# Scaling and combining the next block's x on VectorE, with the stores of the rows split from their gates

## The diff under test

In blocks, the scaling, the four combinations and the seven low parts of the next block's x go from GpSimd to VectorE, spread over the steps: one scaling in steps 2 to 5, the first combination in step 5, three in step 6, low parts in step 7 and behind the last product. GpSimd keeps the scatter of ids. The logits are spread as (5, 5, 5, 5, 4, 4, 4, 0) over the steps. ScalarE copies two quarters of x2 in step 0 and two in step 1, where it copied four in step 0. The rows are stored without their gate column, which has its own tile (gcol) and its own store; SyncE no longer waits for the landing of the rows before it goes on to the next load of x. In the first block weight set 5 is made before set 4, and sets are made later against their use. In attention the order of loads and sets at the start is changed, the twelve loads for the first x are spread over four steps, and GpSimd makes the low part of q before it waits for the next k and q. RANK only renumbers the counts of semaphores for the exchanged sets.

```diff
@@ -60,10 +60,13 @@
...
 RESIDENT = (1, 5)
-LOGITS_AT = (2, 2, 6, 6, 6, 5, 5, 0)
+LOGITS_AT = (5, 5, 5, 5, 4, 4, 4, 0)
 LAST_LOGITS_AT = (4, 4, 8, 8, 8, 0, 0, 0)
...
 STAGED = (3, 4, 3, 4)
+UNIT_AT = {2: 5, 3: 4, 5: 6, 6: 7}
+SUMS_AT = {1: 5, 2: 4, 4: 6, 5: 7}
+RANK = (0, 1, 2, 3, 5, 4, 6, 7)
 STORED = (0, 1, 2, 3, 4, 6, 7)
...
@@ -609,8 +612,8 @@
...
                     sp.wait_ge(lists, 32 + 32 * BQ)
-                    for k in range(DC):
-                        load_x0(k)
+                if late_step(b, c) in (0, 1, 2, 3):
+                    load_x0(late_step(b, c))
                 if at_end(b) and c < AHEAD - 1:
@@ -664,14 +667,14 @@
...
             load_w3(5)
+            load_w3(6)
             store_unit(sp, m, 0)
-            load_w3(6)
+            load_w3(7)
             stored(sp, m, 0)
             load_unit(sp, m, t, 2)
-            store_unit(sp, m, 1)
-            load_w3(7)
             load_v(0, 1)
             load_kq(1)
+            store_unit(sp, m, 1)
             stored(sp, m, 1)
@@ -684,32 +687,33 @@
...
             def x0_scaled(k):
-                pool.wait_ge(m["x_in"], 192)
+                pool.wait_ge(m["x_in"], 48 * k + 48)
                 pool.tensor_tensor(raw0[k], raw0[k], rec0[k], ALU.mult).then_inc(x0_norm, 1)
...
                 more = not (at_end(b) and c == DC - 1)
+                if before(b, c, 1):
+                    q_low(pool, p - 1, 1)
                 if more:
                     pool.wait_ge(kq_in[1 - u], 16 * (2 * b + (c + 1) // 2 + 1))
-                if before(b, c, 1):
-                    q_low(pool, p - 1, 1)
+                    pool.sem_inc(kq_seen, 1)
                 for g in range(NPG):
...
                 late = late_step(b, c)
-                if late in (1, 2, 3, 4):
-                    x0_scaled(late - 1)
-                if late == 5:
+                if late in (2, 3, 4, 5):
+                    x0_scaled(late - 2)
+                if late == 6:
                     pool.wait_ge(x0_norm, DC)
                     combine_t3(pool, m, x0)
-                if late == 6:
+                if late == 7:
                     combine_t1(pool, m, x0, 0)
-                if late == 7:
+                if late == 8:
                     combine_t2(pool, m, x0, 0)
-                if late == 8:
+                if late == 9:
                     combine_t4(pool, m, x0, 0)
-                for n in {8: (B11,), 9: (T1,), 10: (T2,), 11: (B21, B22, T3, T4)}.get(late, ()):
+                for n in {8: (B11,), 9: (T1,), 10: (T2, B21), 11: (B22, T3, T4)}.get(late, ()):
                     x_low(pool, m, x0, 0, n)
@@ -821,8 +825,8 @@
...
                 w34_high(j)
-                if j in (0, 1, 3, 5):
-                    unit_high(act, m, (0, 1, 3, 5).index(j))
+                if j in (1, 2, 4, 5):
+                    unit_high(act, m, (1, 2, 4, 5).index(j))
 
@@ -883,13 +887,12 @@
...
                 w3_piece_low(1, k)
-            unit_sums(dve, m, 0)
             for j in range(OPEN):
...
                 w34_low(j)
-                if j in (1, 3, 5):
-                    unit_sums(dve, m, (0, 1, 3, 5).index(j))
+                if j in (1, 2, 4, 5):
+                    unit_sums(dve, m, (1, 2, 4, 5).index(j))
 
...
@@ -1253,15 +1256,16 @@
...
 
-            def rows_landed(i):
-                sp.wait_ge(rows_out, 16 * BQ * i + 16 * BQ)
-                sp.sem_inc(x2_free, 1)
-
-            def store_block(i):
-                sp.wait_ge(gates_done, i + 1)
+            def store_rows_of(i):
                 for q in range(BQ):
                     sp.wait_ge(x2_sb, BQ * i + q + 1)
-                    sp.dma_start(m["rows"][ds(i * BT + q * P, P), :], x2[:, q]).then_inc(rows_out, 16)
+                    sp.dma_start(m["rows"][ds(i * BT + q * P, P), 0:DM], x2[:, q, 0:DM]).then_inc(rows_out, 16)
+
+            def store_gates(i):
+                sp.wait_ge(gates_done, i + 1)
+                sp.dma_start(m["rows"][ds(i * BT, BT), DM:XW].rearrange("(q p) n -> p (q n)", p=P), m["gcol"][:],
+                             allow_slow_non_contiguous=True
+                             ).then_inc(gate_out, 16)
 
@@ -1269,26 +1273,31 @@
...
             sp.sem_inc(w_here, 16 * CPE)
+            sp.sem_inc(rows_out, 16)
+            sp.sem_inc(gate_out, 16)
 
...
                 load_x(sp, m, 1)
+                load_rec(sp, m, 1, 0, rin[:, 0], r_in[0])
+                load_rec(sp, m, 1, 1, rin[:, 1], r_in[1])
                 sp.wait_ge(p_mm[3], 1)
                 load_unit(sp, m, t, 4)
-                for c in range(DC):
-                    if c >= 2:
-                        sp.wait_ge(x_norm, DC + c - 1)
+                for c in range(2, DC):
+                    sp.wait_ge(x_norm, DC + c - 1)
                     load_rec(sp, m, 1, c, rin[:, c % 2], r_in[c % 2])
-                sp.wait_ge(m["rec_done"], B)
-                store_rec(sp, m, B - 1)
                 sp.wait_ge(p_mm[3], 3)
+                sp.wait_ge(m["wc_hi"], NP * RANK[4] + 1)
+                sp.wait_ge(m["wc_sum"], 4 * RANK[4] + 1)
                 load_unit(sp, m, t, 6)
-                sp.dma_start(m["wgrows"], t["w_gateT"].to_broadcast([P, E * DM])).then_inc(wg_in, 16)
-                store_unit(sp, m, 4)
                 sp.wait_ge(p_mm[3], 4)
...
                 load_unit(sp, m, t, 7)
+                sp.wait_ge(m["rec_done"], B)
+                store_rec(sp, m, B - 1)
+                store_unit(sp, m, 4)
+                sp.dma_start(m["wgrows"], t["w_gateT"].to_broadcast([P, E * DM])).then_inc(wg_in, 16)
                 sp.wait_ge(m["rec_out"], 16 * B + 16)
@@ -1309,32 +1318,33 @@
...
                 slot_after(i, 4, 0)
+                store_rows_of(i - 1)
                 if more:
-                    for c in range(2, DC):
-                        sp.wait_ge(x_norm, DC * i + DC + c - 1)
-                        load_rec(sp, m, i + 1, c, rin[:, c % 2], r_in[c % 2])
+                    sp.wait_ge(x_norm, DC * i + DC + 1)
+                    load_rec(sp, m, i + 1, 2, rin[:, 0], r_in[0])
                 slot_after(i, 6, 2)
+                if more:
+                    sp.wait_ge(x_norm, DC * i + DC + 2)
+                    load_rec(sp, m, i + 1, 3, rin[:, 1], r_in[1])
                 slot_after(i, 7, 3)
...
                     slot_after(i, 0, 4)
+                    slot_after(i, 2, 6)
+                    store_gates(i - 1)
+                    slot_after(i, 3, 7)
                 else:
...
                     load_weights(1)
-                if more:
-                    slot_after(i, 2, 6)
-                store_block(i - 1)
-                if more:
-                    slot_after(i, 3, 7)
-                rows_landed(i - 1)
-                if not more:
+                    store_gates(i - 1)
                     for c in range(2, CPE):
...
                         load_weights(c)
+                    store_rows_of(i)
                     sp.wait_ge(lg_mm, BQ)
...
                     load(CPE)
-                    store_block(i)
+                    store_gates(i)
 
...
@@ -1390,20 +1401,6 @@
...
         def _(pool):
-            def x_prepared(i):
-                pool.wait_ge(x_in, 64 * i + 192)
-                for c in range(DC):
-                    pool.wait_ge(r_in[c % 2], 64 * i + 32 * (c // 2) - 32)
-                    pool.tensor_tensor(raw[c], raw[c], rin[:, c % 2].rearrange("p (t n) -> p t n", t=2), ALU.mult
-                                       ).then_inc(x_norm, 1)
-                pool.wait_ge(x_norm, DC * i + DC)
-                combine_t3(pool, m, xst)
-                combine_t1(pool, m, xst, i)
-                combine_t2(pool, m, xst, i)
-                combine_t4(pool, m, xst, i)
-                for n in range(NP):
-                    x_low(pool, m, xst, i, n)
-
             def scatter_ids(i):
@@ -1414,9 +1411,7 @@
...
             pool.sem_inc(lists_free, 1)
-            x_prepared(1)
             with pool.Fori(1, NB - 1) as i:
-                x_prepared(i + 1)
                 scatter_ids(i - 1)
...
@@ -1565,7 +1563,8 @@
...
                 if q == 0:
-                    act.wait_ge(x2_free, i + 1)
+                    act.wait_ge(lg_done, BQ * E * i + 2)
+                act.wait_ge(rows_out, 16 * BQ * i + 16)
                 act.copy(x2[:, q, 0:DM], x2_ps[q][:]).then_inc(x2_sb, 1)
@@ -1581,28 +1580,30 @@
...
                         evict_u2(act, m, i, j)
-                    if j == 0 and has_before(i):
-                        for q in range(BQ):
-                            evict_x2(i - 1, q)
+                    if j < 2 and has_before(i):
+                        evict_x2(i - 1, 2 * j)
+                        evict_x2(i - 1, 2 * j + 1)
                     if j == (5 if not more else 7) and has_before(i):
...
                         high(i, j - 1)
-                    if not has_before(i) and 2 <= j < 6:
-                        if j == 3:
+                    if not has_before(i) and j in UNIT_AT:
```

(93 more changed lines are left out.)

## The program it belongs to

```python
def phi(x):                                   # attention, 8 x 8 heads, 576 rows, 64 -> 128 features
    proj = np.einsum('bhsd,df->bhsf', x, w_phi)
    proj = proj - np.max(np.abs(proj), axis=-1, keepdims=True)
    return np.concatenate([np.exp(proj), np.exp(-proj)], axis=-1)
q_p, k_p = phi(q), phi(k)
kv = np.einsum('bhsf,bhsd->bhfd', k_p, v)
z = np.sum(k_p, axis=2)
num = np.einsum('bhsf,bhfd->bhsd', q_p, kv)
den = np.einsum('bhsf,bhf->bhs', q_p, z)[..., None] + 1e-06
x = (num / den)                               # turned to 4608 tokens x 512

x = ((x @ w1) * (x @ w2)) @ w3 @ w_out        # 512 -> 1024 -> 1024 -> 512

logits = x @ w_gate                           # 8 experts, one per token
expert_idx = np.argmax(logits, axis=1)
probs = np.exp(logits - logits.max(-1, keepdims=True))
probs /= probs.sum(-1, keepdims=True) + 1e-09
gate_w = probs[np.arange(N), expert_idx]
for e in range(E):
    mask = expert_idx == e
    h = np.maximum(x[mask] @ w1_e[e], 0.0)    # 512 -> 1024
    out[mask] = gate_w[mask, None] * (h @ w2_e[e])
```

## Baseline

| | before |
|---|---|
| median of three runs | 1520.55 us |
| profiled execution, its own time | 1507.97 us |
| span in the profile | 1506.3 us |
| TensorE products busy | 1441.4 us (96%) |
| TensorE weight load busy | 1302.9 us (86%) |
| VectorE busy | 1114.8 us (74%) |
| ScalarE busy | 766.5 us (51%) |
| GpSimd busy | 649.4 us (43%) |
| DMA moved | 281.24 MB, mean 187 GB/s |

### Its profile

One profiled execution on the slowest core, in us unless ns is written; L12 is line 12 of the kernel. 1 busy time (PEld: TensorE's weight loads), 2 busy tenths in 40 slices (PEclk: granted clock), 3 DMA queues, 4 the chain that ended last, 5 costly groups with the idle time before them and its releaser, 6 DMA issues. The chain is left out here.

```text
span 1506.3 us, 34046 instructions
## 1 busy us (share of the span) xinstructions
PE 1441.4 (96%) x9252; PEld 1302.9 (86%) x9253; DVE 1114.8 (74%) x2287; ACT 766.5 (51%) x1812; POOL 649.4 (43%) x770
## 2 busy tenths in 40 slices
PE   9999999999979999989989998999999999999998
PEld 7899999999978988888978888898788877888887
DVE  6678888878858696777868696885877777777553
ACT  5678878778834322223232322224566666666552
POOL 6666767588833523333232443412333333333332
PEclk9999999999999999999999999999999999999999
DMA  7664444533738759686777769675777777775432
GB/s 264 244 157 105 103 111 104 156 99 98 245 96 290 251 177 246 166 218 173 249 135 241 188 237 213 196 198 153 213 214 226 234 234 224 234 237 179 153 136 72
DMA packets 133151, 281.24 MB, mean 187 GB/s; under 512 B 54384, under 2 KB 83824, under 8 KB 128866
## 3 DMA queue, kind: packets, MB, share of 16 engines
q1 hardware_dynamic: 125506, 260.31, 59.4%
q0 software_dynamic: 7584, 20.17, 3.9%
HBM read 217.24 MB, written 64.23 MB: 187 GB/s over the span
## 5 line engine op out<-in xcount | busy, mean ns | idle before, releaser
L196 PE MATMUL bank<-big,xs 128*128 (+1 forms) x2100 | 482.6, 391 | 8.9 <-DVE big L869 3.9
L196 PEld LDWEIGHTS bank<-big,xs 128*128 128x128 f32 x2100 | 393.7, 188 | 94.3 <-issue 5.8
L196 PEld LDWEIGHTS bank<-xs,big 128*128 128x128 f32 x3024 | 373.5, 193 | 46.3 <-ACT evict L385 12.2
L196 PE MATMUL bank<-xs,big 128*128 128x256 f32 x3024 | 380.4, 285 | 33.9 <-ACT evict L385 10.5
L196 PE MATMUL bank<-big 128*128 128x512 f32 (+1 forms) x1632 | 337.3, 349 | 12.1 <-POOL big L560 7.1
L196 PEld LDWEIGHTS bank<-big 128*128 128x128 f32 (+1 forms) x1632 | 251.0, 165 | 45.6 <-DVE big L1758 7.8
L385 ACT COPY evict<-bank 128x256 f32<-128x256 f32 x72 | 27.2, 378 | 240.4 <-PE bank L196 240.4
L982 PE MATMUL bank<-bigf 128*128 128x66 f32 (+1 forms) x1152 | 148.2, 269 | 0.4 <-ACT bigf L766 0.3
L452 POOL TENSOR_TENSOR xs<-arena,xs 128x512 fp32r<-128x512 f32 x56 | 77.0, 1404 | 162.1 <-ACT xs L446 162.1
L982 PEld LDWEIGHTS bank<-bigf 128*128 128x128 f32 x1152 | 142.4, 191 | 1.2 <-ACT bigf L766 0.6
L766 ACT ACTIVATE bigf<-arena 128x256 f32<-128x256 f32 (+1 forms) x320 | 110.3, 398 | 52.3 <-DVE arena L910 46.1
(11 more groups left out here) (227 smaller groups left out, 1857.1 us busy)
## 6 DMA issues: line engine op xcount, KB each, us to landing
big<-w_scratch SPq DMA_DIRECT2D x51, 1792.0 KB, 8.0
arena<-we SPq DMA_DIRECT2D x32, 1024.0 KB, 5.9
arena<-h_scratch SPq DMA_DIRECT2D x148, 128.0 KB
kqraw<-kq SPq DMA_DIRECT2D x32, 576.0 KB, 3.8
h_scratch<-xsf SPq DMA_DIRECT2D x36, 512.0 KB
w_scratch<-big SPq DMA_DIRECT2D x7, 1792.0 KB, 8.3
rows_scratch<-arena SPq DMA_DIRECT2D x36, 256.5 KB, 6.4
xT_scratch<-arena SPq DMA_DIRECT2D x32, 288.0 KB
```

The lines of the kernel that those rows point to most:

```text
L196: ins = nc.tensor.matmul(out, left[a], right[b], start=first and n == 0, stop=last and n == 2, **more)
```

## On the chip

Slower: a run takes 2.6% more time than it did.

The changed kernel took 1555.35 us (median of four runs, 1552.87 to 1556.2) against 1519.2 us before: a ratio of 1.0256 (95% interval 1.0204 to 1.0308), slower by 2.6%, where 1487 us was forecast. The four executions of the kernel before took 1505.4 to 1520.7 us.

What follows compares the result with a forecast made beforehand. TensorE, busy for 96% of the span, was taken as the bound, so only its waits could be won. Savings of 21 + 3 + 4 = 28 us off the profiled 1508 gave 1480, set to 1487 us; range 1468 to 1508.

Steps and rivals of the forecast that it cites:

- 21 of the 29 us: Block stage: TensorE's waits for ScalarE's eviction, w_scratch loads and VectorE's low parts and sums come to 29 us; 21 saved.
- late attention: TensorE waits 4.4 us for GpSimd's low part of q, held by kq behind twelve x loads; new order saves 4.
- the seam between attention and blocks: Set 5 first removes an 8 us loss; low parts of sets 4, 6 and 7 give back 5; net 3 saved.
- most of it fits: Block steps: VectorE's fifteen added operations, 10 us a block, and five logits, 3.1 us, mostly fit TensorE's 8.1 us steps.
- The strongest way to a slower time: Blocks: reciprocal rows or late casts hold in-order VectorE, its sums stall TensorE 5 us or more a block; 1540 us.
- GpSimd's drag on VectorE: Blocks: beside GpSimd's 1.3 us operations VectorE's grow from 0.68 to 1.48 and 0.42 to 1.51 us; this ends.
- the 8 us: Seam: VectorE sits 7.81 us on a weight load, TensorE stands 6.69, then 42 products take 6.71 instead of 5.20.

## Looking back

### Why the prediction was wrong

The prediction counted 21 of the 29 us for which TensorE waits in the blocks as saved, 4 us in late attention and, net, 3 us at the seam between attention and blocks. It forecast 28 us of gain; the kernel became 36 us slower, 1555.4 us against 1519.2.

**What made it slower.** The main cause lies at VectorE's six returns to the top of its block loop. At each it stood before its second sum, up to 14.2 us and 58.9 us in all, TensorE waited 67.9 us in all for that sum, and five packets of the instruction queue came with each return. That they bring the loop's code again is how I read it; the view names neither their engine nor what they hold. The change lengthened the loop's body from 253 to 284 instructions and moved its start from place 684 of the program to 702. Instruction packets rose from 29 to 59. Neither the work nor its order is to blame: the changed kernel moved by 21 instructions, with nothing else altered, took 1472.1 us, with 29 packets; the kernel before with mere satisfied waits in the loop, to 284 instructions, took 1577.3 us with 59 packets. From the last operation of the loop's first pass to that of its seventh the changed kernel took 465.6 us (559.99 to 1025.55), and 385.9 us when moved by 21 instructions. These 80 us in six returns are nearly all of the 83 us between the two.

**Length and place.** Bodies of 284 were slow from places 684, 702 and 830 and fast from 723; one of 281 was fast from 679 (1480.6 us) and slow from 693 (1555.6 us). The packets hold 8.1 KB (0.48 MB / 59). My estimate of borders every 128 or 64 places rests on these six runs alone. By it a body of at most 257 instructions would be fast from any place; those of 253 and 238 were fast, and none between 253 and 281 was run. At one return VectorE stood 7.50 us before its first sum (3.53 in the kernel moved by 21 instructions) and 7.64 us before its second (1.09 there), and three instruction packets landed meanwhile.

**Why VectorE stands so long stays open.** It is tempting to blame the load of x, which the change issues some 8 us earlier: 0.9 us ahead of the last operation of a pass (713.40 against 714.29 us), where the kernel before issued it 7.8 us behind that operation (639.98 against 632.16). The runs speak against it. The longest stand, 14.2 us, had 12 GB/s of DMA traffic beside it from 800 to 810 us, where the run's mean is 181, and no instruction packet landed between those times. And the kernel before with a longer body, whose x load still waited for the stores, lost 73 us in the same way. Neither the traffic nor the load's time was varied alone.

**The step that failed** is the one that put the fifteen operations into VectorE's loop at no cost but their own time ("most of it fits"). The strongest way to a slower time fails with it, and so does the range: I let VectorE be late only by its operations and by data, and forecast 1540 us for that. I never asked whether a loop of more instructions costs anything by itself. At the place where this one lay it cost 80 us.

**VectorE's work: right.** I expected the fifteen operations, 10 us a block, to fit, and GpSimd's drag on VectorE to end. With the body shortened to 238 instructions and all the work in it, the kernel took 1476.3 us and VectorE's busy time grew by 7 us in all; the elementwise product of 256 columns fell from 730 to 418 ns on average, and was back at 780 ns with the x work back on GpSimd. Moving the x work to VectorE is worth 10 to 14 us (1486.4 us with it on GpSimd; with it on VectorE and no instruction packets in the blocks 1476.3 us in the shortened body and 1472.1 us in the moved one).

**The 21 us in the blocks: right in size, partly wrong in cause.** I expected them from two things: ScalarE's four copies of x2 split over two steps, and a load of x that no longer waits behind the stores of the rows. Undoing the early stores and waiting for their landing again cost 1.4% (ratio 0.9942 against 0.9807), with 14.9 us of waits for weight sets: the load of x and the sets were indeed in each other's way. But splitting the four copies brought nothing that could be measured (0.9826 with all four in step 0). What had held ScalarE was the wait on the landed rows before the copies, 16.2 us in seven waits of the kernel before.

**Late attention: right, and too small.** I expected 4 us from making the low part of q before the wait for k and q. Undone together with the spreading of the x loads, it cost 0.8% (1490.0 us, 0.9888 against 0.9807) and the end of attention came 10.7 us later. Part of this lies at the start, where the same order saves TensorE a wait of 2.6 us; the two changes were not undone apart.

**The seam: the 8 us went, and more came back than I took.** With weight set 5 made first the wait of 6.69 us for a weight set's load is gone. I gave back 5 us, because the low parts of the other sets are now made one step ahead of their use, behind the x work. In the shortened body they cost TensorE 8.9 us in three waits, and after two of them its next 42 products took 6.8 us where 5.2 is usual. That makes 12 us where the kernel before lost 8 to 9, so this part brings nothing and by these rows costs some 3 us. Putting those low parts ahead of the x work cut the waits to 3.4 us and brought 1467.8 us.

**The sum.** Moved by 21 instructions, and so without the stands, the changed kernel is at 1472.1 us, a ratio of 0.980; the forecast of 1487 against 1520.6 is 0.978. The terms that I summed were nearly right together, in part by luck, since late attention brought more and the seam less than I took. One that I didn't have was worth 83 us between two runs of different groups, 4.5% (69 us) by their ratios to the kernel before, and 80 us in the traces.

### What to carry to other kernels

When operations move into a loop of an engine, count that engine's instructions in the body, with its waits and register steps, and compare the packets of the instruction queue before and after: here the four kernels with 23 to 25 of them between 570 and 950 us took 1555 to 1577 us, and those with none took 1465 to 1519 us. The signature here was an idle stretch at the first operations of the body, ended by "issue" or put down to something that had long been done; dropping covered waits or moving the loop by 21 instructions undid it. Loads that share a queue are worth the same look: here an x load that no longer waits on landed stores was worth 1.4%, and splitting ScalarE's copies nothing.

### What the runs showed of the hardware

- What the loop cost on VectorE depended on where its code lay: the same 284 instructions took 1555.4, 1472.1 and 1560.6 us for the kernel, moved by 0, 21 and 128 instructions.
- In the changed kernel a pass of the loop was 13 us longer on average than in the one moved by 21 instructions (80 us over six returns), with stands of VectorE up to 14.2 us before one operation and five packets of about 8 KB for each return. The longest stand came with 12 GB/s of other traffic beside it. 43 further instructions in the body, satisfied waits, cost 4 us over the run where no instruction packets came in the blocks (1480.6 against 1476.3 us, intervals overlapping).
- TensorE's granted clock fell with the stalls: 0.94 between 400 and 1050 us, against 0.99 before and 0.99 in the kernel moved by 21 instructions. After some idle stretches the next 42 products of 128x256 took 6.8 us where 5.2 is usual, but the stretch's length alone didn't decide it: in the shortened body they took 6.8 us after 3.39 and 3.10 us and 5.29 after 2.38, in the changed kernel 6.79 us after 2.45 and 5.29 after 3.17.
- VectorE's product of two tensors in SBUF was slower with GpSimd at work beside it: means for 128x256 from 600 to 900 us are 730 ns before (GpSimd busy for 104.9 us), 418 with GpSimd's x work moved away (19.4 us), and 780 with it moved back (121.6 us). The sums that read a PSUM bank stayed at 415 to 419 ns in all three.
